# The low part of w2 on VectorE in the first expert layer

**Profiler page.** One profiled execution on the slowest core, in us unless ns is written; L12 is line 12 of the kernel. 1 busy time (PEld: TensorE's weight loads), 2 busy tenths in 40 slices (PEclk: granted clock), 3 DMA queues, 4 the chain that ended last, 5 costly groups with the idle time before them and its releaser, 6 DMA issues. The chain is left out here.

```text
span 2468.3 us, 57352 instructions
## 1 busy us (share of the span) xinstructions
PE 2256.1 (91%) x15678; PEld 2080.7 (84%) x15678; DVE 2061.0 (83%) x4493; ACT 1229.4 (50%) x2380; POOL 1627.7 (66%) x1678
## 2 busy tenths in 40 slices
PE   7999999999998939888888888889399999999998
PEld 5888888888887938888888888888379999999998
DVE  3888888888885789799999999999887777777775
ACT  2111111111111239666666666665487777777775
POOL 1999999999993140655555555555306777777776
PEclk8999999999997559999999999999699999999999
DMA  3111111111111250111111111112401111111111
GB/s 101 49 48 54 48 51 51 48 54 48 50 42 53 107 179 1 31 35 34 34 34 34 34 34 38 35 35 32 145 3 36 40 42 42 43 41 43 41 42 28
DMA packets 95438, 119.52 MB, mean 48 GB/s; under 512 B 14640, under 2 KB 81203, under 8 KB 95284
## 3 DMA queue, kind: packets, MB, share of 16 engines
q1 hardware_dynamic: 76788, 81.81, 11.0%
q0 software_dynamic: 18624, 37.40, 7.0%
HBM read 82.51 MB, written 37.55 MB: 49 GB/s over the span
## 5 line engine op out<-in xcount | busy, mean ns | idle before, releaser
L1029 POOL DMA_INDIRECT xg_a<-token_rows,idx_a x194 | 185.2, 955 | 386.9 <-DVE idx_a L1179 352.9
L322 ACT ACTIVATE uparts<-us 128x540 fp32r<-128x540 f32 x64 | 41.9, 654 | 589.9 <-PE bank L351 492.6
L1039 POOL DMA_INDIRECT out<-orow,idx x194 | 257.8, 1329 | 98.6 <-DVE idx L1240 51.1
L1029 POOL DMA_INDIRECT xg_b<-slot_rows,idx_b x194 | 191.1, 985 | 149.0 <-DVE idx_b L1179 90.8
L1071 PE MATMUL bank<-xt_a,w1s_a 128*128 128x256 f32 x776 | 225.3, 290 | 56.7 <-DVE dest L1191 56.6
L1197 DVE SCALAR_TENSOR_TENSOR ht_a<-bank,ht_a 128x512 fp32r<-128x512 f32 x388 | 248.1, 679 | 4.5 <-ACT ht_a L1156 4.4
L1197 DVE SCALAR_TENSOR_TENSOR ht_b<-bank,ht_b 128x512 fp32r<-128x512 f32 x388 | 248.3, 681 | 0.7 <-ACT ht_b L1156 0.6
L414 DVE TENSOR_TENSOR tmp<-bank,consts 90x512 f32<-90x512 f32 (+1 forms) x320 | 197.3, 616 | 52.6 <-POOL yb L498 39.5
L1004 POOL TENSOR_TENSOR w2s_a<-w_whole,w2s_a 128x1024 fp32r<-128x1024 f32 x97 | 232.9, 2401 | 7.6 <-DVE w2s_a L1184 5.6
L1071 PE MATMUL bank<-ht_a,w2s_a 128*128 128x256 f32 x776 | 228.2, 294 | 0.0
L1071 PE MATMUL bank<-ht_b,w2s_b 128*128 128x256 f32 x776 | 227.2, 293 | 0.0
(11 more groups left out here) (195 smaller groups left out, 7654.9 us busy)
## 6 DMA issues: line engine op xcount, KB each, us to landing
slot_rows<-srow SPq DMA_DIRECT2D x49, 258.0 KB
token_rows<-arow SPq DMA_DIRECT2D x18, 645.0 KB, 2.9
us<-xc SPq DMA_DIRECT2D x64, 180.0 KB, 2.4
vs<-vc SPq DMA_DIRECT2D x64, 180.0 KB, 2.3
xe<-xc SPq DMA_DIRECT2D x64, 180.0 KB, 2.3
raw_a<-w1a SPq DMA_DIRECT2D x8, 512.0 KB, 6.7
w_whole<-w2a SPq DMA_DIRECT2D x8, 512.0 KB, 7.5
raw_b<-w1b SPq DMA_DIRECT2D x8, 512.0 KB, 6.4
```

The source lines that it names most:

```text
L322: nc.scalar.activation(uparts[:, r, 0].rearrange("p s n -> p (s n)"), us[:, r].rearrange("p s n -> p (s n)"), ACT.Copy).then_inc(u_hi, 1)
L1029: nc.gpsimd.indirect_dma_start(xg[:, 2 * r + c, :], None, source, bass.IndirectOffsetOnAxis(ap=idx[:, 2 * r + c:2 * r + c + 1].bitcast(U32 ...
L1039: nc.gpsimd.indirect_dma_start(target, bass.IndirectOffsetOnAxis(ap=idx2[:, 2 * r + c:2 * r + c + 1].bitcast(U32), axis=0), orow[:, 2 * r ...
```

**Old kernel.**

| what | value |
|---|---|
| median of 3 runs | 2470.09 us (2468.71 to 2472.24) |
| the profiled execution's span | 2468.3 us |
| mixture stage of layer a, first to last w2 subtraction on GpSimd | 995.2 to 1722.2 us |
| mixture stage of layer b, first to last w2 subtraction on VectorE | 1852.9 to 2448.2 us |
| 1100 to 1300 us (layer a): busy PE, DVE, ACT, POOL | 176.56, 189.42, 122.94, 113.50 us of 200 |
| 1900 to 2300 us (layer b): busy PE, DVE, ACT, POOL | 400.00, 316.77, 315.83, 299.63 us of 400 |
| granted TensorE clock in both stretches | 1.00 |
| row turning in layer a, 1100 to 1500 us (L1103) | 36.7 us in 52 pairs |
| row turning in layer b, 1900 to 2300 us (L1106) | 24.3 us in 64 pairs |

**Task.**

```python
def _moe_ref(x, w_gate, w1, w2):
    ...
    for e in range(E):                    # E = 8
        mask = expert_idx == e
        xe = x[mask]                      # rows of 128
        h = np.maximum(xe @ w1[e], 0.0)   # 128 -> 1024
        ye = h @ w2[e]                    # 1024 -> 128
        out[mask] = gate_w[mask, None] * ye
```

**Modification.** In layer a `split_w2` is called on VectorE, directly behind `stage_w2` of the same pair, and no longer on GpSimd. GpSimd's stage then holds only the gathers. Layer b is as it was.

```diff
@@ def split_w2(eng, ops, g, r):
         at = expert(eng, g)
         eng.wait_ge(w2_hi, g + 1)
         wait(eng, y_done, g - 1)
-        if first:
-            eng.sem_inc(issued, 1)
         ops.tensor_tensor(w2s[:, r, 1, :], w2_whole[:, bass.ds(at, FF)], w2s[:, r, 0, :].bitcast(F32),
                           ALU.subtract).then_inc(w2_staged, 1)
@@ GpSimd
                 if on(i, -2):
                     gather(i + 2, half + 1, r)
-                if first and on(i, 0):
-                    split_w2(pool, nc.gpsimd, i, r)
                 if not first and on(i, 2):
                     scatter(i - 2, r)
@@ VectorE
                 if on(i, 0):
                     stage_w2(i, r)
-                    if not first:
-                        split_w2(dve, nc.vector, i, r)
+                    split_w2(dve, nc.vector, i, r)
                     for b in range(2 + r):
                         keep_hidden(i, r, b)
```

**Forecast.** The prediction took VectorE to bound layer a's mixture stage: 2.09 us returned less 1.40 us added gives 0.69 us per pair, 66 us over 96 intervals. It forecast 2470 - 68 = 2402 us, range 2380 to 2425 us.

**Effect.** Run time went down by 3.2%.

The changed kernel took 2392.7 us in the median of 4 runs (2391.97 to 2396.4), the kernel before 2471.16 us (2468.71 to 2475.24) beside it. The ratio is 0.968, with a 95% interval of 0.967 to 0.970: 78 us faster.

The account below looks back on a forecast made before the run.

Parts of the forecast that it names:

- VectorE sets the pace in layer a: Mixture stage of layer a: VectorE, 95% busy against TensorE's 88%, limits the 97 pairs at 7.57 us each.
- The copies are long because GpSimd subtracts: Layer a's dest and idx copies, 1440 and 987 ns, are held until GpSimd's 2400 ns subtraction ends; should fall to 0.17 us.
- VectorE takes on 1.40 us a pair: Layer a: the subtraction moved to VectorE costs 1.23 us plus a 0.17 us wait in front, per pair.
- Nothing outside the stage changes: Outside layer a's mixture stage: the rest of the kernel is untouched by the change.
- TensorE's floor near 6.5 us: Layer a: TensorE needs near 6.5 us per pair, below the predicted 6.88 us, so it does not stop the gain early.
- The gathers are issued earlier and more evenly: Layer a's gathers: claimed to be issued earlier and more evenly, though some interlocking stays; no size given.
- The way to slower: Layer a's copies stay long for another reason, such as gathers; VectorE carries 1.40 us more per pair: 2604 us; slower 0.03.
- the sum: Layer a's loop: a net 0.69 us less per pair, 66 us over 96 intervals.
- the return: Layer a: VectorE time given back by the two shortened copies, 1.27 + 0.82 = 2.09 us per pair.

**Why the prediction was right.**

The main cause of the outcome: in the kernel before, GpSimd's 2.40 us subtraction held VectorE's two-element copies until it ended, and VectorE set the pace of the stage. The move took 2.11 us of held time out of each pair and put 1.35 us of work in. Writing the two copies in another VectorE form, a maximum over one element, with the subtraction left on GpSimd, brought 2471.2 to 2392.3 us, as far as the change (2392.7 us). That the two times are equal is partly chance: there 2.14 us of hold went and 1.28 us came back on other VectorE operations. The same form in the changed kernel gained only 2.7 us. A subtraction on GpSimd whose result nobody reads, put into the changed kernel, cost 139 us.

- **VectorE sets the pace in layer a: right.** It was 94% busy before, and 0.76 us less VectorE time per pair came out as 0.78 us less per pair, 75.1 us over 96 intervals. After the change both engines are near their limit, TensorE at 97 and VectorE at 92% busy, but VectorE still costs time: with the subtraction on no engine the kernel took 2362.4 us.
- **The copies are long because GpSimd subtracts: right.** The prediction read this from one copy that ended 0.03 us behind GpSimd. In the trace every long copy of the stretch lay beside a subtraction, and none beside only a gather. After the change they took 160 and 162 ns. The predicted return was 2.09 us a pair, the rows give 1.28 + 0.83 = 2.11. The Trainium skill, page SBUF — State Buffer, section Who interferes with whom, says that VectorE's copies in their two-port mode and GpSimd's operations take one shared pair of ports, each for a whole instruction. For the subtraction the trace agrees, with copies that ended 0.02 to 0.04 us behind it; for a gather it does not in full, as 26 copies that began 0.30 us into one passed in 0.15 to 0.16 us.
- **VectorE takes on 1.40 us a pair: the mis-sized term.** It added the duration of the subtraction, 1.23 us, and the wait ahead of it, 0.17 us. But neighbouring VectorE records overlap, and from start to start the subtraction added 1.35 us (1.96 against 0.61 us). So 2.11 - 1.35 = 0.76 us net, 73 us, where the prediction had 0.69 and 66. The measured 0.78 us leave 0.02 us a pair unassigned.
- **Nothing outside the stage changes: nearly right.** 3.1 of the 78.1 us between the profiled executions lay outside the interval between the subtractions, most of it 2.1 us ahead of the first, which now need not go through GpSimd's queue behind the gathers. That reason is argued, not shown.
- **TensorE's floor near 6.5 us: right.** With the subtraction on no engine, a pair took 6.45 us with TensorE busy 399.51 of 400 us. The pair of the changed kernel, at 6.79 us, stayed above it.
- **"The gathers are issued earlier and more evenly": "earlier" not shown, "evenly" hardly.** Between 1100 and 1500 us the gathers of successive pairs began by turns about 5.56 and 9.68 us apart before, and 5.21 and 8.35 us after. GpSimd still waited up to 5.2 us for an index, and a gather grew from 956 to 1207 ns. TensorE waited for gathered rows 0.3 us in 400, so it did not matter.
- **The way to slower, copies long for another reason such as the gathers: excluded.** 27 dest copies beside a gather took 0.15 to 0.17 us before the change already, and with the subtraction gone all were short. A gather can hold a copy, but briefly: with the subtraction on no engine 30 copies took 0.30 us beside one in place of 0.16.

The time of 2392.7 us lies in the range of 2380 to 2425 us, 9 us below the forecast of 2402. The loop gave 75.1 us where the sum had 66: 5 us of the difference come from the mis-sized term (0.05 us a pair), 2 from the return (0.02) and 2 are unassigned (0.02). Outside the loop 3.1 us came, where the forecast had taken off 2 us with no reason given, and the kernel before measured 2471.2 us beside the change and not 2470.1.

**What to carry to other kernels.**

A tiny VectorE copy with a mean far above its minimum is a copy that is held: split its records into short and long and look at what GpSimd does beside the long ones. The cost of a large operation on GpSimd beside a busy VectorE is the time for which it holds VectorE's next operation of a kind that can be held, not GpSimd's own load: here 2.40 us on an engine 57% busy cost more than 1.23 us on an engine 94% busy. Freeing one held operation passes the hold on to the next one that can be held, and only the difference is gained: 0.86 of 2.14 us a pair here. To gain all of it, either the whole run of VectorE work under the GpSimd operation must be of a form that is not held, or the operation must go; no run here tried the first.

**What the runs showed of the hardware.**

- Whether a VectorE operation was held went by its form and operands, not by its size. Beside a GpSimd subtraction, copies and multiply-by-one from SBUF to SBUF were held, and so was a product of two SBUF operands of 128x32 (mean 1269 ns against 193 in the changed kernel). The maximum over an axis of one element, of the same two numbers, took 141 to 145 ns, and the subtraction of hidden rows with one operand in PSUM took 677 to 684 ns in the mean in all of these kernels. The Trainium skill, in the same section of SBUF — State Buffer, says that VectorE's reductions never contend with GpSimd and that operations with two SBUF inputs contend with GpSimd's reads; the trace agrees, with 145 and 1269 ns.
- A VectorE subtraction stretches a gather on GpSimd too. In the changed kernel 60 gathers that no subtraction on VectorE touched, or that had begun under the high copy, took 0.94 us in the mean, and 58 that began during the subtraction took 1.03 to 1.92 us, 1.48 in the mean. With the subtraction on no engine the mean of all was 0.97 us. One that began at 1311.36 beside a subtraction from 1311.23 to 1312.46:

```profile
1311.36 1.92 POOL L1027 DMA_INDIRECT xg_a<-token_rows,idx_a  x1 [2.92 <-DVE idx_a L1175]
1313.58 0.94 POOL L1027 DMA_INDIRECT xg_a<-token_rows,idx_a  x1 [0.30 <-issue]
```

- In the kernel before, a dest copy recorded from 1305.15 us was held although the subtraction is recorded only from 1305.62 us, with a gather before it from 1304.65 to 1305.60. All 25 long dest copies of the stretch began 0.50 to 0.51 us into a gather. A gather can hold a copy itself, for a part of its time: copies that began 0.30 us into one passed in 0.15 to 0.16 us, and copies that began 0.63 us into one, in the kernel with the subtraction on no engine, took 0.30 us and ended with it. So the copy at 1305.15 may have been held by the gather first, and by the subtraction right behind it. No run tested that by itself, and spans on GpSimd are rough.
- GpSimd's subtraction took 2.40 us with two different operands, and 1.90 us with the same operand twice and a plain fp32 result. The two differences were not taken apart.
